# Carrying the phase sum of a gated linear attention from unit to unit: a row transfer and one subtraction instead of a matrix product

## The diff under test

The constant `last` and its product are gone. The first chunk of a unit is summed with `tri` alone. Before that, in the 8 units that don't begin a batch, one VectorE operation on one row subtracts the carried fraction from the first row of the angles; that row of 384 numbers was brought from partition 127 to partition 0 of a new tile, `carry`, by a transfer that ScalarE starts a unit earlier. In the second chunk, the product with `last` is replaced by one of the same size: the matrix of ones times the first chunk's angles. In the 4 units that begin a batch nothing is carried.

```diff
-        eye, tri, last, ones = (sb(n, [P, P]) for n in ("eye", "tri", "last", "ones"))
+        eye, tri, ones = (sb(n, [P, P]) for n in ("eye", "tri", "ones"))
+        carry = sb("carry", [P, HD])
...
+        def n_carry(u):
+            return (UPB - 1) * (u // UPB) + u % UPB
...
# ScalarE, polar, slot 23
                     nc.scalar.activation(T2[:], FR[:], ACT.Sin, scale=-2 * SIN_PI).then_inc(pol_a, 1)
+                    if u + 1 < UNITS and (u + 1) % UPB:
+                        wait(act, carried, n_carry(u))
+                        act.dma_start(carry[0:1, :], FR[P - 1:P, 1, :]).then_inc(carry_in, 16)
...
# VectorE, polar, slot 18
                     stt(T3[:], T3[:], 1.0 / PI, AR[:], ALU.mult, ALU.add).then_inc(pol_v, 1)
+                    if u % UPB:
+                        done(V_THETA)
+                        dve.wait_ge(carry_in, 16 * n_carry(u))
+                        tt(T3[0:1, 0, :], T3[0:1, 0, :], carry[0:1, :], ALU.subtract).then_inc(carried, 1)
...
# TensorE, polar, slots 19 (t = 0) and 21 (t = 1)
-                    mm(pW[:, 0:HD], tri[:], T3[:, t, :], start=True, stop=False)
-                    mm(pW[:, 0:HD], last[:], FR[:, 1 - t, :], start=False, stop=True).then_inc(phase_sum, 1)
+                    if t == 0 and u % UPB:
+                        pe.wait_ge(carried, n_carry(u))
+                    if t == 1:
+                        mm(pW[:, 0:HD], ones[:], T3[:, 0, :], start=True, stop=False)
+                    mm(pW[:, 0:HD], tri[:], T3[:, t, :], start=(t == 0), stop=True).then_inc(phase_sum, 1)
```

More of the change, by code:

```diff
@@ L84, in constants @@
         masks[:, l, :] = (s[:, None] % BAND // h) == 2 * (np.arange(HALF)[None, :] // h)
-    last = np.zeros((P, P), np.float32)
-    last[P - 1, :] = 1.0
     return {
@@ L91, in constants @@
         "c_tri": (s[:, None] <= s[None, :]).astype(np.float32),
-        "c_last": -last,
         "c_right_angle": np.full((P, 1), PI / 2, np.float32),
@@ L148, in attention_and_mlp1 @@
 def attention_and_mlp1(nc, psum, shared, q, k, v, a_re, a_im, wg, wv, wo, rms_g, w1, w2, w3,
-                       c_masks, c_eye, c_eye_band, c_tri, c_last, c_right_angle, c_ones, y_dram, x1_dram):
+                       c_masks, c_eye, c_eye_band, c_tri, c_right_angle, c_ones, y_dram, x1_dram):
     f32, f32r, i32 = mybir.dt.float32, mybir.dt.float32r, mybir.dt.int32
@@ L211, in attention_and_mlp1 @@
         pol_v, pol_a, phase_sum, rotated = s1("pol_v"), s1("pol_a"), s1("phase_sum"), s1("rotated")
+        carry_in, carried = s1("carry_in"), s1("carried")
         tr_ready, tr_copied, decays_doubled = s1("tr_ready"), s1("tr_copied"), s1("decays_doubled")
@@ L386, in _ @@
             sp.dma_start(masks[:], c_masks).then_inc(const_in, 16)
-            for dst, src in ((eye, c_eye), (eye_band, c_eye_band), (tri, c_tri), (last, c_last), (right_angle, c_right_angle), (ones, c_ones)):
+            for dst, src in ((eye, c_eye), (eye_band, c_eye_band), (tri, c_tri), (right_angle, c_right_angle), (ones, c_ones)):
                 sp.dma_start(dst[:], src).then_inc(const_in, 16)
@@ L624, in _ @@
                 polar(0, slot)
-            act.wait_ge(const_in, 16 * 8)
+            act.wait_ge(const_in, 16 * 7)
             nc.scalar.activation(minus_eye[:], eye[:], ACT.Copy, scale=-1.0).then_inc(minus_done, 1)
@@ L853, in _ @@
                 polar(0, slot)
-            dve.wait_ge(const_in, 16 * 8)
+            dve.wait_ge(const_in, 16 * 7)
             periods(part)
@@ L1031, in part @@
                         polar(u + 1, slot)
-            pe.wait_ge(const_in, 16 * 8)
+            pe.wait_ge(const_in, 16 * 7)
             pe.wait_ge(cleared, 3)
```

## The computation

```python
def _attn_ref(q, k, v, a_re, a_im):          # B, H, S, D = 4, 8, 768, 48
    mag = np.sqrt(a_re * a_re + a_im * a_im)
    scale = np.minimum(mag, 0.999) / (mag + 1e-06)
    a_re_n, a_im_n = (a_re * scale, a_im * scale)
    for t in range(S):
        ar, ai = (a_re_n[:, :, t, :, None], a_im_n[:, :, t, :, None])
        new_re = ar * S_re - ai * S_im
        new_im = ar * S_im + ai * S_re
        kv = np.einsum('bhd,bhe->bhde', k[:, :, t], v[:, :, t])
        S_re, S_im = (new_re + kv, new_im)
        y[:, :, t] = np.einsum('bhd,bhde->bhe', q[:, :, t], S_re)
...
# y (3072 tokens x 384) -> RMS norm, silu(x@w_gate) * (x@w_val) @ w_out (384 -> 1536 -> 384)
# -> max(x@w1, x@w2, x@w3) @ w_out2 (384 -> 768 -> 384)
```

## Baseline

| what | value |
|---|---|
| time, median of 3 (lowest to highest) | 1351.65 us (1349.07 to 1351.67) |
| profiled execution: its time, its span | 1350.4 us, 1348.6 us |
| granted TensorE clock, mean | 0.99 |
| PE busy | 1278.2 us (95%), 11248 instructions |
| DVE busy | 821.5 us (61%), 1156 instructions |
| ACT busy | 576.3 us (43%), 1072 instructions |
| POOL busy | 98.6 us (7%) |

### Its profile

The page is one execution under the profiler, slowest core; times in us unless marked ns, Lnnn a source line. Parts: engine busy times, 40 slices in busy tenths (PEclk is TensorE's granted clock), DMA queues, the critical chain, the costliest instruction groups (busy, mean ns, idle before and its releaser), DMA issues. The chain is left out here.

```text
span 1348.6 us, 26938 instructions
## 1 busy us (share of the span) xinstructions
PE 1278.2 (95%) x11248; PEld 1043.3 (77%) x11248; DVE 821.5 (61%) x1156; ACT 576.3 (43%) x1072; POOL 98.6 (7%) x174
## 2 busy tenths in 40 slices
PE   1898989999999999999999999999998999999999
PEld 0777778777777777777777787777786788888888
DVE  6675858787786878797787868754432333222322
ACT  2656564534555454544455454433422222122121
POOL 0111111000101010010101010000000000000000
PEclk9899999999999999999999999999999999999999
DMA  9212020301222030301222030202100211011000
GB/s 288 41 31 54 21 64 8 75 11 31 48 54 54 8 76 8 91 17 25 54 54 54 12 73 7 54 10 98 48 24 11 72 48 36 12 47 42 6 24 24
DMA packets 157882, 61.11 MB, mean 45 GB/s; under 512 B 127169, under 2 KB 155457, under 8 KB 157761
## 3 DMA queue, kind: packets, MB, share of 16 engines
q1 hardware_dynamic: 154304, 54.67, 16.3%
q10 hardware_dynamic: 3456, 4.72, 1.0%
HBM read 45.22 MB, written 14.16 MB: 44 GB/s over the span
## 5 line engine op out<-in xcount | busy, mean ns | idle before, releaser
L1180 PE MATMUL psum<-wg_hi,w_hi 128*128 128x512 f32 x648 | 200.9, 391 | 4.4 <-DVE wg_hi L1145 4.4
L916 PEld LDWEIGHTS psum<-QK_T 96*64 96x64 f32 x4608 | 146.5, 138 | 60.2 <-issue 31.2
L916 PE MATMUL psum<-QK_T 96*64 96x32 f32 x4608 | 162.6, 224 | 7.0 <-DVE QK_T L769 6.9
L1180 PEld LDWEIGHTS psum<-wg_hi,w_hi 128*128 128x128 f32 x648 | 122.3, 189 | 30.1 <-DVE wg_hi L1145 4.8
L1151 DVE TENSOR_TENSOR max<-max,psum 128x512 f32<-128x512 f32 x36 | 24.8, 688 | 176.4 <-ACT max L1114 176.4
L1180 PE MATMUL psum<-wg_hi,w_lo 128*128 128x512 f32 x324 | 126.8, 392 | 0.0
L769 DVE TENSOR_TENSOR QK_T<-QK_T,work 96x1024 f32<-96x1024 f32 x72 | 87.8, 1219 | 32.7 <-PE psum L916 32.2
L577 ACT ACTIVATE h_hi<-SG 128x512 fp32r<-128x512 f32 x72 | 45.5, 632 | 143.8 <-DVE SG L824 143.8
L573 ACT ACTIVATE SG<-psum 128x512 f32<-128x512 f32 x72 | 42.8, 595 | 146.7 <-PE psum L993 146.4
L981 PE MATMUL psum<-h_hi,wo_hi 128*128 128x512 f32 x216 | 91.8, 425 | 5.6 <-DVE h_lo L828 5.5
L769 DVE TENSOR_TENSOR QK_T<-QK_T,TOT 96x1024 f32<-96x1024 f32 (+1 forms) x72 | 82.1, 1141 | 19.1 <-PE psum L911 14.8
(11 more groups left out here) (157 smaller groups left out, 2500.8 us busy)
## 6 DMA issues: line engine op xcount, KB each, us to landing
work<-in_a_re SPq DMA_DIRECT2D x24, 192.0 KB, 3.2
work<-in_a_im SPq DMA_DIRECT2D x24, 192.0 KB, 3.7
work<-in_q SPq DMA_DIRECT2D x24, 192.0 KB, 4.0
work<-in_k SPq DMA_DIRECT2D x24, 192.0 KB, 3.8
work<-in_v SPq DMA_DIRECT2D x24, 192.0 KB, 3.9
y_dram<-Y SPq DMA_DIRECT2D x48, 96.0 KB, 2.0
X<-y_dram SPq DMA_DIRECT2D x12, 384.0 KB, 3.5
X<-x_dram SPq DMA_DIRECT2D x12, 384.0 KB, 4.5
```

The costliest lines, as they stand in the source:

```text
L916: m = mm(pL[cols, l % 2, h * HALF:(h + 1) * HALF].rearrange("p (n x) -> p n x", x=x), KT[:, h, cols], QT[:, h, cols].rearrange("p (n two x ...
L1180: m = mm(pH[:, 3 * (j % 2) + b, :], w, x[:, c, :], start=(n == 0), stop=(n == 3 * KC - 1))
```

## Forecast, written ahead of the run

The prediction took TensorE, issuing attention and MLP products almost without a gap, to bound the kernel. Its terms, -1.4 - 1.5 + 0.8 = -2.1 us, gave 1349.6 us, with a range of 1345.8 to 1352.8 us.

## On the chip

Change in run time: -0.39%.

| what | before | after |
|---|---|---|
| time, median of 7 (lowest to highest) | 1351.51 us (1349.07 to 1351.67) | 1345.36 us (1344.82 to 1347.75) |
| ratio, 95% interval | | 0.9961 (0.9949 to 0.9973) |
| profiled execution: its time, its span | 1350.4 us, 1348.6 us | 1346.7 us, 1344.9 us |
| granted TensorE clock, mean of the profiled execution | 0.990 | 0.992 |

The account below looks back on a forecast made before the run.

Parts of the forecast that it names:

- At most some 12 products of 0.65 us to be gained: In TensorE's stream, removing 12 products with `last` would alone be worth up to 7.2 us, most expected lost.
- The eight carries: In 8 units with a carry, VectorE ends 0.55 us later, mostly hidden: +0.1 us each, +0.8 us together.
- The three later batch starts: In three later units that begin a batch, VectorE releases the next attention product 0.5 us earlier: -1.5 us.
- The start: At the start, everything is one chain and ScalarE waits for the removed product: about 1.4 us saved in full.
- The named way to the other side: Row operation exceeds 0.55 us or VectorE's delay passes on, 0.6 us in each of 8 units: about 1353.6 us.

## Review

### Why the prediction was right in its mechanism and short in its size

The prediction was 1349.6 us, 2.1 us faster than before, from three terms, with a range of 1345.8 to 1352.8 us and with no change beyond 0.2% as the likeliest case. Measured were 6.1 us by the first medians (ratio 0.9961, 0.9949 to 0.9973) and 2.9 us when both kernels ran again (ratio 0.9981, 0.9970 to 0.9993). The first median of the changed kernel, 1345.36 us, lies 0.4 us under the range; before's 1351.51 us times the ratio, 1346.2 us, lies just inside it. The terms of the forecast end 3.4 us above that; what lies between came mostly with the clock, which had no term, so that the range comes this close is luck.

*The main cause.* The measured gain has two parts: about 1.9 us less work on the chain (1.7 us in the two profiled executions), and a higher mean clock of TensorE. At the same granted clock (0.992, lines through 66 executions of before and 19 of the changed kernel) the two take 1348.4 and 1346.5 us. The rest goes with the number of stretches at 1.2 GHz, 3 to 4 us long, each costing about 1.5 us: 40 of 66 executions of before had a mean clock of 0.990, and 2 of 19 of the changed kernel. The means over these executions, 0.9909 and 0.9922, are worth 1.2 us at 0.95 us for each 0.001. The first comparison showed more: before's median was 1351.5 us there and 1349.0 to 1349.8 us in three later sets of 27, 10 and 29 executions. The clock of those first executions isn't on record, save the profiled one's (0.990), and at 0.990 before took anything from 1348.7 to 1351.8 us; so some 1.5 to 2 us of the first 6.1 us aren't traced to a cause. The later sets of before lie lower by about as much, so chance in its first set is likely; it isn't shown.

*At most some 12 products of 0.65 us to be gained.* Right as a bound, and right that most of it would be lost. With the row operation and its transfer left out of the changed kernel, the trace gained 0.38 to 0.59 us over before at each of the eight carries, 3.8 us in sum; with them it lost 0.8 us. The row operation on VectorE (0.55 us) stands ahead of the operation that TensorE waits for next, and so it costs 3.8 + 0.8 = 4.6 us of chain: that is where the gain of the removed products went.

*The eight carries (units that don't begin a batch), +0.8 us forecast.* The step was that VectorE's operation ends 0.55 us later and that the slack ahead of the attention product hides most of it. Measured +0.81 us in the trace: VectorE's operation ended 0.59 us later. In the three units in which it used to end 0.64 us before the attention product began, the shift was hidden; in the five with 0.43 to 0.50 us, 0.13 to 0.21 us came through. The phase sum itself started 0.33 us later in the unit read for the forecast (0.38 forecast) and was hidden behind the same wait. Four other places, for which the sum had no term, add +0.12 us together.

*The three later batch starts, -1.5 us forecast.* Measured -0.35, -0.58 and -0.37 us, -1.3 us. There is no row operation there, and the next attention product waits for VectorE as forecast (0.81 us). It follows the last operation on the angles by 2.13 us instead of 2.5 to 2.7 us: the forecast gave each of the three 0.5 us, the largest of them reached 0.58 us.

*The start, -1.4 us forecast.* Measured -1.28 us by the product itself. With the product left out at unit 0 alone, the whole kernel took 1347.18 us against 1349.15 us, ratio 0.9985 (0.9974 to 0.9996).

*What failed.* The sum held TensorE's clock fixed between the two kernels; it had no term for it, and the page of before gave a hint (mean 0.99) that wasn't priced. That term is worth 1 us in the repeated comparison (2.9 - 1.9) and at most 4 us in the first (6.1 - 1.9, with the chance in before's set), against 2.1 us for the whole forecast. It also bent the chances: no change within 0.2% was given 0.50, and the first comparison passed 0.2% clearly (0.27 to 0.51%), the second lies around it (0.07 to 0.30%). The named way to the other side, the row operation's delay passing on down the chain with 0.6 us in each of 8 units, did not come: at most 0.21 us passed on in any.

*What stays open.* Why the clock of the changed kernel falls less often isn't settled. The product left out at unit 0 alone, which moves everything behind it by 1.3 us, gave the same mean clock as the changed kernel (0.9921 over 10 executions against 0.9922 over 19, and 0.9909 over 66 of before), which points to the earlier start, though ten executions between 0.990 and 0.995 can be that high by chance. But the kernel without the row operation has the same earlier start and 0.9904. So a shift of the order of work against something outside the kernel fits as well, and no run here separates the two.

### What to carry to other kernels

A product taken from a full TensorE is worth only what the next wait lets through: look for the operation that releases the next product, and put nothing new ahead of it, not even one row, which costs as long as 128 rows. When two kernels differ by a few tenths of a per cent, read the granted clock of each execution and compare at the same clock, or take more executions on both sides, before anything is put down to the change. Here leaving the product out at the batch starts alone, with no row operation, was at least as good as the whole change at one clock (1345.4 against 1346.5 us).

### What the runs showed of the hardware

The granted clock fell with TensorE busy throughout. Every fall between 260 and 890 us, 24 in nine traces of seven kernels, begins behind the 12 one-column products that compute the means: the first slow wide product starts 1.3 to 2.5 us after the first of them. They take 1.4 to 1.5 us and stand in most kernels right behind 32 narrow products (1.1 us). The profile shows no idle time of TensorE ahead of any of them. That these products bring the falls about isn't shown: of 81 such places in the nine traces 57 pass without one, and falls at 40, 70, 106 and 183 us in some of the traces don't follow these products. Each of the 24 lasted 3 to 4 us except one, which lasted 17 us. Which of the nine such places falls is different from execution to execution: 274, 428, 502, 656 and 886 us in one of before, 500, 654 and 884 us in another.

The Trainium skill, "TensorE: Matmul & The Clock Gate", section "What's actually happening", has only two levels, 1.2 and 2.4 GHz, and the windows here agree: 0.50 inside a fall and 1.00 outside. Its section "HAM oscillation — how this bites in real kernels" ties falls to idle gaps of TensorE, in its example waits for transfers. This case shows falls behind narrow products with no gap in the profile, so the measurement goes further than the page. The fall between the two MLPs follows a gap, here a wait for VectorE, and is of the kind that the page tells of (timeline of before, TensorE; the windows give a clock of 1.00 ahead of the gap and 0.50 from 1048 to 1050 us):

```profile
1041.33 0.40 PE L981 MATMUL psum<-h_hi,wo_lo 128*128 128x512 f32 x1
1046.11 0.75 PE L1180 MATMUL psum<-wg_hi,w_hi 128*128 128x512 f32 x2 [4.39 <-DVE wg_hi L1145]
1046.68 0.61 PE L1180 MATMUL psum<-wg_hi,w_lo 128*128 128x512 f32 x1
```
